# Interleaving rounded weights and their residues word by word, in one tile each for z, v and the projections

## The edit

The rounded words and the residues had a tile each; now word k of both lies at 2k and 2k + 1 of one tile, for z, v and w. Everything that names `z_hi`, `z_lo`, `v_hi`, `v_lo`, `w_hi` or `w_lo` keeps its indices, and gets views whose columns are two words (8 bytes) apart: TensorE's weight loads, ScalarE's rounding and VectorE's splitting. The gated parts of the last two blocks, which stream, lie unbroken in the new v tile, hi rows and then lo rows. The bytes in all are the same.

```diff
+        def parts(tile):
+            both = tile[:, :].rearrange("p (k t) -> p k t", t=2)
+            return both[:, :, 0], both[:, :, 1]
...
-        z_hi = sb("z_hi", [P, PAIRS * P], F32R)
-        z_lo = sb("z_lo", [P, PAIRS * P], F32R)
+        z_hi, z_lo = parts(sb("z_parts", [P, 2 * PAIRS * P], F32R))
...
-        v_hi = sb("v_hi", [P, TILES * MODEL], F32R)
-        v_lo = sb("v_lo", [P, TILES * MODEL], F32R)
+        v_parts = sb("v_parts", [P, 2 * TILES * MODEL], F32R)
+        v_hi, v_lo = parts(v_parts)
...
-        w_hi = sb("w_hi", [P, WPIECES * RAW], F32R)
-        w_lo = sb("w_lo", [P, WPIECES * RAW], F32R)
+        w_hi, w_lo = parts(sb("w_parts", [P, 2 * WPIECES * RAW], F32R))
...
             step = 2 * PITCH if m == BLOCKS - 2 else 2 * LAST_PITCH
-            at = (FP * 2 * PITCH if m == BLOCKS - 1 else 0) + F * step
-            return [part[:, at:at + step].rearrange("p (r k) -> p r k", r=2)[:, :, SHIFT:] for part in (v_hi, v_lo)]
+            at = (FP * 4 * PITCH if m == BLOCKS - 1 else 0) + F * 2 * step
+            rows = v_parts[:, at:at + 2 * step].rearrange("p (t r k) -> p t r k", t=2, r=2)
+            return rows[:, 0, :, SHIFT:], rows[:, 1, :, SHIFT:]
```

## The computation

```python
scores = (1 / S) * np.matmul(z, z.transpose(0, 2, 1))    # z: (4, 3136, 64)
attn   = np.maximum(scores, 0.0) ** 2
x      = u * np.matmul(attn, v)                          # u, v: (4, 3136, 256)

h      = np.maximum(x @ w_in, 0.0)                       # w_in: (256, 1024)
conv   = sum(conv_w[k] * shift(h, k) for k in range(3))  # along the sequence, zero padded
y      = (h / (1 + np.exp(-conv))) @ w_out               # w_out: (1024, 256)
```

## The kernel as it stood

| what | us |
|---|---|
| median of 2 runs (1586.21 and 1586.49) | 1586.35 |
| span of the profiled execution (no device time of its own was recorded) | 1584.6 |
| VectorE busy | 1392.3 (88%) |
| ScalarE busy | 1167.4 (74%) |
| DMA engines, share of the span (three queues together) | about 10% |

### Profiler output for the unedited kernel

One profiled execution on the slowest core, in us unless ns is written; L12 is line 12 of the kernel. 1 busy time (PEld: TensorE's weight loads), 2 busy tenths in 40 slices (PEclk: granted clock), 3 DMA queues, 4 the chain that ended last, 5 costly groups with the idle time before them and its releaser, 6 DMA issues.

```text
span 1584.6 us, 37693 instructions
## 1 busy us (share of the span) xinstructions
PE 1579.9 (100%) x15584; PEld 1559.3 (98%) x15584; DVE 1392.3 (88%) x1959; ACT 1167.4 (74%) x2009; POOL 4.5 (0%) x14
## 2 busy tenths in 40 slices
PE   9999999999999999999999999999999999999999
PEld 8999999999999999999999999999999999999998
DVE  8898888899988888889998888888999888888888
ACT  8777767778776767678776777777877667777777
POOL 0000000000000000000000000000000000000000
PEclk9999999999999999999999999999999999999999
DMA  4100000112000000011210000001210000000000
GB/s 155 46 19 31 13 19 31 53 45 65 20 27 19 31 13 19 30 53 46 66 34 13 19 30 13 19 31 54 64 52 22 12 32 14 19 32 14 17 20 31
DMA packets 29770, 53.16 MB, mean 34 GB/s; under 512 B 2720, under 2 KB 19744, under 8 KB 29600
## 3 DMA queue, kind: packets, MB, share of 16 engines
q1 hardware_dynamic: 29600, 50.76, 9.8%
HBM read 37.89 MB, written 12.85 MB: 32 GB/s over the span
## 4 chain that ended last, share of the span: by engine, by line
PE 99%; DMA 0%; DVE 0%; SPq 0%; ACT 0%; issue 0%
PE ps_av L510 50%; PE ps_h L540 16%; PE ps_y L566 16%; PE ps_s L426 12%; PE ps_y L510 2%; PE ps_y L609 1%; PE ps_s L609 0%; PE ps_y L540 0%; DMA raw<-first_all 0%; PE ps_s L467 0%; PE ps_h L426 0%; PE ps_s L459 0%; PE ps_h L586 0%; PE ps_s L464 0%; PE ps_av L426 0%; PE ps_y L482 0%
## 5 line engine op out<-in xcount | busy, mean ns | idle before, releaser
L697 ACT ACTIVATE attn<-ps_s 128x448 f32<-128x448 f32 (+2 forms) x650 | 318.3, 542 | 374.3 <-PE ps_s L426 371.1
L908 DVE SCALAR_TENSOR_TENSOR attn<-ps_s,attn 128x448 f32<-128x448 f32 (+2 forms) x650 | 374.7, 618 | 120.0 <-ACT attn L697 118.4
L510 PE MATMUL ps_av<-attn_hi,v_lo 64*128 64x448 f32 (+2 forms) x2646 | 440.3, 359 | 0.0
L510 PE MATMUL ps_av<-attn_hi,v_hi 64*128 64x448 f32 (+2 forms) x2646 | 440.1, 359 | 0.1
L510 PE MATMUL ps_av<-attn_lo,v_hi 64*128 64x448 f32 (+2 forms) x2646 | 439.7, 359 | 0.0
L929 DVE TENSOR_TENSOR attn_lo<-attn,attn_hi 128x896 fp32r<-128x896 f32 (+3 forms) x363 | 382.4, 1053 | 55.8 <-ACT attn_hi L706 32.2
L706 ACT ACTIVATE attn_hi<-attn 128x896 fp32r<-128x896 f32 (+3 forms) x363 | 336.0, 926 | 0.9 <-DVE attn L908 0.9
L510 PEld LDWEIGHTS ps_av<-attn_hi,v_hi 64*128 64x128 f32 x2646 | 318.7, 184 | 2.5 <-PE ps_av L510 0.3
L510 PEld LDWEIGHTS ps_av<-attn_lo,v_hi 64*128 64x128 f32 x2646 | 318.8, 184 | 2.3 <-DVE attn_lo L929 0.4
L510 PEld LDWEIGHTS ps_av<-attn_hi,v_lo 64*128 64x128 f32 x2646 | 318.8, 184 | 1.9
L426 PE MATMUL ps_s<-z_mv,z_hi 64*128 64x448 f32 (+2 forms) x1296 | 277.0, 359 | 0.0
(11 more groups left out here) (137 smaller groups left out, 1889.8 us busy)
## 6 DMA issues: line engine op xcount, KB each, us to landing
u_sb<-u_win SPq DMA_DIRECT2D x24, 448.0 KB, 3.8
out<-y_sb SPq DMA_DIRECT2D x21, 448.0 KB, 2.9
raw<-v_all SPq DMA_DIRECT2D x36, 256.0 KB, 2.8
raw<-first_all SPq DMA_DIRECT2D x23, 256.0 KB, 2.7
z_raw<-z_win SPq DMA_DIRECT2D x23, 224.0 KB, 3.8
raw<-z_all SPq DMA_DIRECT2D x9, 256.0 KB, 3.4
u_sb<-u_win SPq DMA_DIRECT2D x3, 512.0 KB, 4.1
out<-y_sb SPq DMA_DIRECT2D x3, 512.0 KB, 2.6
```

Source lines behind the costliest of these rows:

```text
L510: done = mm(av_bank(n)[:, c, 0:WIDTHS[n]], v[rows, j * MODEL + c * P:j * MODEL + (c + 1) * P], a[rows, 2 * slot(n, p) + e, 0:WIDTHS[n]], s ...
L697: act.activation(attn[:, slot(n, p), e, 0:WIDTHS[n]], scores_bank(n, p)[:, e, 0:WIDTHS[n]], ACT.Relu, scale=1.0 / SEQ / SEQ).then_inc(relu ...
L908: dve.scalar_tensor_tensor(a, scores_bank(n, p)[:, e, 0:WIDTHS[n]], 0.0, a, ALU.max, ALU.mult).then_inc(attn_ready, 1)
```

## Expected

TensorE was taken to bound the kernel from end to end, busy for 1579.9 us. With loads hidden, rounding off the path and last streams unbroken, the sum was 1586 plus or minus a few us; forecast 1585 us, 1530 to 1670.

## On the chip

Change in run time: +1.6%.

The kernel takes 1612.38 us (1612.33 and 1612.44) in place of 1586.35 us (1586.21 and 1586.49): 1.0164 times as long, with a 95% interval of 1.0143 to 1.0186. It is 26.0 us slower, which is 3.3 ns for each of the 7792 pairs of matmuls (15584 matmuls; 144 of them use all rows, and are counted in pairs like the others).

The account below looks back on a forecast made before the run.

Parts of the forecast that it names:

- the largest chance: Whole kernel: time within 2% of before, chance 0.42; faster or slower by over 2% had 0.29 each.
- the sum: Whole kernel: loads hidden, rounding off the path, streams of the last two blocks unbroken; 1586 plus or minus a few us.
- loads under a stream cost nothing until they are longer than the pair: TensorE's weight loads: some 87 ns to spare under a 448-wide pair, so three quarters longer before a pair feels it.
- it looks like a cost of the stream, not of the loads: TensorE's pairs: excess of 13 ns at 448 columns and 6 at 256 grows with columns, while loads stay the same.
- the excess of 13 ns: TensorE's 448-wide pairs: one every 200 ns, while 448 columns stream in 187 ns at 2.4 GHz.
- the loads' own length has room: TensorE's weight loads: two fit into 113 ns, the distance of 256-wide pairs, leaving some 87 ns under a 448-wide pair.
- the way to the slower side: TensorE's weight loads: spaced words slow the pairs, to 1790 us or, milder, near 1650; slower by over 2% had 0.29.
- Its milder form: TensorE's matmuls: loads and streams get into each other's way more often, and the kernel ends near 1650 us.
- Its stronger form: TensorE's weight loads: twice the stretches of memory, twice as long, 226 ns a pair instead of 200, up to 1790 us.
- the spaced writes don't matter: ScalarE's rounding of v: 29.7 us in all, over 400 us idle; even doubled it stays off the path.
- a gain: TensorE's pairs: if the 13 ns are collisions, spacing may avoid part; all, 1483 us; faster by over 2% had 0.29.

## Review

### Why the prediction was wrong in its forecast of no change

The forecast was 1585 us, no change, within 1530 to 1670; the time is 1612.4 us. The loss of 1.6% is well outside the measurement's uncertainty. That the time lies in the range, and within 2% of the time before, which was given the largest chance, is luck as far as the mechanism goes: the sum had no term for what happened, and the effect happened to be small.

- **The main cause.** Weight loads whose words lie two apart slow the matmuls that stream different words beside them, though the loads themselves are done in time: 3.3 ns for each of 7792 pairs is the 26.0 us. With the step of two for v alone the kernel took 1601.7 us; the pairs that load v went at 203.4 ns in place of 200.0, and those that load z and w stayed at 200. With v's two parts in one tile but in unbroken blocks of 128 words it took 1586.2 us. When the streams beside the loads of v read one word over and over, which leaves out the attention product, a 448-wide pair took 189.1 ns with the step and 189.2 without. So the extra needs a stream that reads different words; a load that is longer by itself would have kept it. That the two get into each other's way where they read memory is the plain reading of this, but where they meet was not shown.
- **The step that failed: loads under a stream cost nothing until they are longer than the pair.** The prediction let a load get longer "by three quarters before a pair feels it", because two loads fit into 113 ns and a pair takes 200. With the step of two the loads still fitted, at no more than 120 ns, and the pairs lost 3.3 ns each all the same, on average. The sum of "1586 plus or minus a few us" left out this term of 26 us.
- **The reason given for it: "it looks like a cost of the stream, not of the loads".** A pair takes 200 ns where its 448 columns need 187, and the prediction held the excess of 13 ns for the stream's own, because it was larger for wider pairs. That inference does not hold: the extra that the loads' step brought is larger for wider pairs too, 3.4 ns at 448 columns and 4.5 at 512. Why it grows, with the same loads, is open. The 13 ns themselves are not settled either. With the stream of one word they fell to 2.5 ns, beside unbroken loads, so most of them need a stream that reads different words; whether they need the loads as well was not shown, since no stream here ran without loads beside it.
- **Right: the loads' own length has room.** The prediction gave two loads 113 ns under a 200 ns pair. With the step of two, 256-wide pairs of the attention product went at 120 ns where they had 118, so the loads were still far from setting the pace of a 448-wide pair.
- **Right in kind, wrong in size: the way to the slower side.** Its milder form, loads and streams getting into each other's way more often, fits what happened, at 1612 us and not near 1650. Its stronger form, a load twice as long and 226 ns a pair, does not come with a step of two; it came with a step of four, at 235 ns, and 1733 us with v alone.
- **Right: the spaced writes don't matter.** ScalarE's rounding of a piece of v went from 632 to 675 ns, off the path; 99% of the chain that ended last stayed TensorE's.
- **Not borne out: a gain.** The prediction left open that the new spacing avoids part of the 13 ns; every width of pair got slower instead. Streams of one word beside the loads of v brought the kernel to 1547.0 us, but only by leaving out the attention product.

The Trainium skill's page SBUF — State Buffer, in its section "Door 1: The DMA port swizzle", says in a note that memory is read in lines of 16 bytes and that two hits in a line are enough for full bandwidth. The note itself goes on to give "4 fp32" as how far one can stride for free. By the two hits, a step of two four-byte words is free and a step of four is not. The length of the loads agrees with the two hits and not with a free step of four: the 256-wide pairs go at 118 ns unbroken, 120 with a step of two, and 233 with a step of four. The kernel's time agrees with neither, since a step of two cost 26 us through the streams. The same page's section "Who interferes with whom" gives TensorE two independent read ports and says that it never waits on anyone. The measurements speak against taking the two reads as independent: the same step of two in the loads made a 448-wide pair 3.4 ns longer beside streams that read different words, and no longer beside streams of one word.

### What to carry to other kernels

In a kernel that TensorE bounds, keep the words of a stationary operand adjacent: a step of two words cost 3.3 ns a pair here, a step of four 35 ns. A load that is hidden under a stream is not yet free: here it slowed the stream beside it without setting the pace. Compare the distance of matmuls with what their columns need at the granted clock. To see whether a difference comes of loads and stream together, measure it once with the streams as they are and once with streams that read one word: a cost of the loads alone stays, one that needs both goes. An excess that grows with the width of the stream does not show that the stream alone makes it.

### What the runs showed of the hardware

- Beside unbroken loads, a pair of 448 columns takes 200.0 ns when its stream reads different words and 189.2 ns when it reads one word; 228.9 and 215.9 ns for 512 columns. Beside streams of one word, 64 more columns cost 26.7 ns, or 0.417 ns each, which is one column per cycle at the granted 2.4 GHz.
- With a step of two words in the loads, the pairs whose streams read different words take 203.4 and 233.4 ns, and those with streams of one word 189.1 and 215.7, as with unbroken loads. So stepped loads and reading streams slow the pair together.
- The cost of a load of 128 words jumps with the step: 256-wide pairs take 118 ns with unbroken loads, 120 with a step of two, 233 with a step of four and 241 with eight. Beside a stream of one word they take 112 ns unbroken and 118 with a step of two. With a step of four the pace is nearly the same for 256, 448 and 512 columns (233, 235 and 238 ns).
- ScalarE's writes show the same kind of jump: 632 ns for 512 unbroken words a partition, 675 ns with a step of two, 1140 ns with a step of four, 1223 ns with eight.
